# The gate's normalisation spread over seven steps of the first expert, its maximum taken on TensorE, the first expert scaled at its end

**Profile.** How to read it: one execution, slowest core, us unless ns; L and a number is a source line. 1 busy time by engine, 2 the same in 40 slices (tenths; PEclk the granted TensorE clock), 3 DMA queues, 4 the chain that set the end, 5 groups by cost and what they waited for, 6 DMA issues and landing times.

```text
span 1159.6 us, 21721 instructions
## 1 busy us (share of the span) xinstructions
PE 1126.0 (97%) x6929; PEld 1015.5 (88%) x6929; DVE 725.7 (63%) x1463; ACT 507.8 (44%) x1173; POOL 438.1 (38%) x507
## 2 busy tenths in 40 slices
PE   5999999999999789999999999999999999999998
PEld 4777779999999578989989989989899999998997
DVE  5888865345356776567566665665656756666564
ACT  4787866566566323323333233333332333323331
POOL 4777740000032414434334344252442534434331
PEclk9999999999999989999999999999999999999999
DMA  4512122002001002011110111111101111011002
GB/s 108 172 38 68 34 73 73 0 1 74 1 0 56 19 9 64 20 55 55 37 54 18 54 54 36 54 42 48 46 27 54 54 36 54 18 54 55 19 7 75
DMA packets 62126, 52.78 MB, mean 46 GB/s; under 512 B 32256, under 2 KB 49664, under 8 KB 62080
## 3 DMA queue, kind: packets, MB, share of 16 engines
q1 hardware_dynamic: 62080, 52.20, 14.7%
HBM read 49.83 MB, written 2.36 MB: 45 GB/s over the span
## 4 chain that ended last, share of the span: by engine, by line
PE 90%; DVE 5%; issue 3%; POOL 1%; SPq 1%; ACT 0%; DMA 0%; DVEq 0%; POOLq 0%; ACTq 0%
PE ps_y L1391 39%; PE ps_h L1391 26%; PE ps_g L1391 17%; PE ps_o L1391 3%; PE ps_s L1391 2%; PE ps_p L1420 1%; PE ps_o L1432 1%; POOL prob L519 1%; DVE xbl L956 1%; DVE nrm_e L996 0%; DVE zl L1163 0%; DVE negmax L1013 0%; DMA beta_all<-in_beta_dram 0%; DVE nrm L992 0%; DVE xl L956 0%
## 5 line engine op out<-in xcount | busy, mean ns | idle before, releaser
L828 ACT ACTIVATE zh<-h 128x256 fp32r<-128x256 f32 (+1 forms) x256 | 112.2, 444 | 340.2 <-POOL h L590 129.8
L1391 PE MATMUL ps_y<-w2c_h,zh 128*128 128x512 f32 x512 | 202.8, 396 | 0.0
L1391 PE MATMUL ps_y<-w2c_l,zh 128*128 128x512 f32 x512 | 202.6, 396 | 0.0
L1391 PE MATMUL ps_y<-w2c_h,zl 128*128 128x512 f32 x512 | 200.0, 391 | 0.0
L585 POOL TENSOR_TENSOR h<-u,p 128x256 f32<-128x256 f32 (+1 forms) x64 | 56.9, 890 | 363.0 <-DVE u L1140 355.9
L1163 DVE SCALAR_TENSOR_TENSOR zl<-h,zh 128x256 fp32r<-128x256 f32 (+1 forms) x256 | 172.1, 677 | 9.0 <-ACT zh L828 8.8
L1391 PEld LDWEIGHTS ps_y<-w2c_h,zl 128*128 128x128 f32 x512 | 96.7, 189 | 22.0
L1281 DVE SCALAR_TENSOR_TENSOR acc<-ps_y,weight,acc 128x512 f32<-128x512 f32 x120 | 88.0, 743 | 40.1 <-PE ps_y L1391 40.1
L1391 PEld LDWEIGHTS ps_y<-w2c_h,zh 128*128 128x128 f32 x512 | 96.8, 189 | 13.5
L1391 PEld LDWEIGHTS ps_y<-w2c_l,zh 128*128 128x128 f32 x512 | 97.0, 189 | 11.8
L590 POOL TENSOR_TENSOR h<-h,p 128x256 f32<-128x256 f32 (+1 forms) x64 | 60.8, 949 | 97.5 <-DVE h L1151 97.5
(11 more groups left out here) (205 smaller groups left out, 3083.7 us busy)
## 6 DMA issues: line engine op xcount, KB each, us to landing
rc<-in_moe_w_dram SPq DMA_DIRECT2D x64, 512.0 KB, 3.7
raw<-in_moe_w_in_dram SPq DMA_DIRECT2D x2, 2048.0 KB, 8.4
raw<-in_moe_w_out_dram SPq DMA_DIRECT2D x2, 2048.0 KB, 11.2
out_dram<-acc SPq DMA_DIRECT2D x9, 256.0 KB, 2.0
q_nat<-in_q_dram SPq DMA_DIRECT2D x16, 128.0 KB, 2.4
k_nat<-in_k_dram SPq DMA_DIRECT2D x16, 128.0 KB, 2.4
v_nat<-in_v_dram SPq DMA_DIRECT2D x16, 128.0 KB, 2.4
z_nat<-in_z_prev_dram SPq DMA_DIRECT2D x8, 64.0 KB, 2.9
```

Source lines behind the costliest of these rows:

```text
L828: act.activation(z_place(u, quarter, 0), rows, ACT.Relu).then_inc(e_hi, 1)
L1391: last = pe.matmul(dst, a[x], b[y], start=start and i == 0, stop=stop and i == 2)
```

**Timings so far.**

| what | us |
|---|---|
| median of 3 runs | 1161.59 (1160.53 to 1162.7) |
| the profiled execution, whole | 1161.71 |
| its span, first to last instruction | 1159.6 |
| TensorE busy in the span | 1126.0 (97%) |
| VectorE / ScalarE / GpSimd busy | 725.7 / 507.8 / 438.1 |
| mean granted clock of TensorE | 0.994 |

**Computes.**

```python
logits = x @ w_gate                      # 1152 x 8
logits = logits - logits.max()
P = np.exp(logits)
for _ in range(8):
    P /= P.sum(1, keepdims=True) + 1e-09
    P /= P.sum(0, keepdims=True) + 1e-09
    P *= N / E
for e in range(E):
    h = np.maximum(x @ w1[e], 0.0)
    ye = h @ w2[e]
    out += P[:, e:e + 1] * ye
```

**Change tried.**

1. The maximum over the partitions is taken by TensorE: a transpose of the 128 maxima into one row of `bank_sk`, a `tensor_reduce` of that row with the sign turned on VectorE, and a product of ones with that one number, which puts it on all partitions. The GpSimd instruction goes.
2. The low parts of the tokens that step 2 needs (`tokens_lo`, seven of them) were ahead of step 0 on VectorE. Three stay there, four are spread over step 0.
3. The exponential moves behind two `relu_hi` on ScalarE. `sk_rows(0)` moves to the end of step 0. The rounds are placed by a table, `SK_AT`, in steps 1 to 6, which go into the second half of the first expert, and their column sums go into unused columns of bank a (after P7) or bank c (after T2). So the column sum waits also for the reader of that bank, and the next P1 or P5 for the round that reads the sum.
4. Both halves of the first expert are summed unweighted (a copy, then an add), at the same places as in every other half. Nine ScalarE instructions multiply the sum by the first column of `weight`, in step 3 of the second half and step 0 of the third. The adds of later experts wait for them (`scaled`).
5. In ScalarE's program the second expert is written out, and the loop starts at the third.

```diff
+    SK_AT = [(1, "T2"), (2, "P7"), (2, "T2"), (3, "T2"), (4, "P7"), (4, "T2"), (5, "T2"), (6, "P7")]
+        sums_at = lambda it: (bank_a if SK_AT[it][1] == "P7" else bank_c)[:, 384:384 + NTT * E]
...
-            pool.wait_ge(g_max, 1)
-            pool.partition_all_reduce(sk_max[:, 1:2], sk_max[:, 0:1], P, ROPS.max).then_inc(g_max, 1)
...
+            def scale_first(s, u, tiles):
+
+                for k in tiles:
+                    i = k if u == 3 else TA + k
+                    act.wait_ge(sk, 8 * SK)
+                    act.wait_ge(z_drained, ZT + i + 1)
+                    act.activation(acc[:, i, :], acc[:, i, :], ACT.Copy, scale=weight[:, i, 0:1]).then_inc(scaled, 1)
...
+                        if scales:
+                            scale_first(s, u, range(0, 2))
                         relu_hi(V, v, "21")
+                        if scales:
+                            scale_first(s, u, range(2, TA if u == 3 else TB))
...
                 if first and half == 0:
-                    dve.tensor_scalar(here, y, weight[:, i, 0:1], None, ALU.mult).then_inc(z_drained, 1)
-                else:
+                    dve.tensor_copy(here, y).then_inc(z_drained, 1)
+                elif first:
+                    dve.wait_ge(z_drained, ZT * (s - 1) + i + 1)
+                    dve.tensor_tensor(here, y, here, ALU.add).then_inc(z_drained, 1)
+                else:
+                    if half == 0 and k == 0:
+                        dve.wait_ge(scaled, TA if u == 1 else ZT)
...
-                            sk_step(0)
+                            tokens_b(6)
+                        if first and (U, "P7") in SK_AT:
+                            sk_step(SK_AT.index((U, "P7")))
...
+                        if first and (U, "T2") in SK_AT:
+                            sk_step(SK_AT.index((U, "T2")))
                         if drains:
                             drain_z(e, half, u, 2, first)
                         relu_lo(V, v, "21")
...
                     elif name == "P1":
                         pe.wait_ge(h11_done, U)
+                        if isinstance(s, int) and (U - 2, "P7") in SK_AT:
+                            pe.wait_ge(sk, 8 * SK_AT.index((U - 2, "P7")) + 5)
...
                         if start:
-                            pe.wait_ge(sk, 8 * SK)
+                            pe.wait_ge(g_exp, 1)
...
-            def column_sums(it):
+            def column_sums(it, U):
+
+                if SK_AT[it][1] == "P7":
+                    pe.wait_ge(h11_done, U + 2)
+                else:
+                    pe.wait_ge(t12_done, U + 2)
                 pe.wait_ge(sk, 8 * it + 4)
-                pe.matmul(bank_sk[:, P:P + NTT * E], ones[:, :], weight[:, :, :].rearrange("p t e -> p (t e)"),
+                pe.matmul(sums_at(it), ones[:, :], weight[:, :, :].rearrange("p t e -> p (t e)"),
...
-            SUMS = {(0, "T1"): 0, (0, "T2"): 1, (0, "P4"): 2, (0, "T3"): 3,
-                    (1, "P5"): 4, (1, "P7"): 5, (1, "T1"): 6, (1, "T2"): 7}
```

More of the change, by code:

```diff
@@ L65, in build @@
     SK = 8
+    SK_AT = [(1, "T2"), (2, "P7"), (2, "T2"), (3, "T2"), (4, "P7"), (4, "T2"), (5, "T2"), (6, "P7")]
+    assert len(SK_AT) == SK
     SCALE = D ** -0.5
@@ L294, in build @@
         g_max = sem("g_max")
+        g_row = sem("g_row")
+        g_all = sem("g_all")
         g_exp = sem("g_exp")
@@ L297, in build @@
         sk_sum = sem("sk_sum")
+        scaled = sem("scaled")
         xa_sum, xa_hi, xa_lo = sem("xa_sum"), sem("xa_hi"), sem("xa_lo")
@@ L904, in expert @@
                         new = u >= 2 and not final
+                        scales = isinstance(s, int) and (s, u) in ((1, 3), (2, 0))
                         if new:
@@ L921, in expert @@
                             weights2_hi(s, 1)
+                        relu_hi(V, v, "22")
+                        relu_hi(V, v, "12")
                         if start and u == 0:
@@ L925, in expert @@
                                            bias=sk_max[:, 2:3]).then_inc(g_exp, 1)
-                        relu_hi(V, v, "22")
-                        relu_hi(V, v, "12")
+                        if scales:
+                            scale_first(s, u, range(0, 2))
                         relu_hi(V, v, "21")
+                        if scales:
+                            scale_first(s, u, range(2, TA if u == 3 else TB))
             expert(0, True, False)
-            with act.Fori(1, E - 1) as e:
+            expert(1, False, False)
+            with act.Fori(2, E - 1) as e:
                 expert(e, False, False)
@@ L1227, in _, with tokens_b @@
             relu_lo(0, 0, "21")
-            for x in XORDER:
+            def tokens_b(x):
                 tokens_lo(x, 2 * NA, NB, xbh, xbl, xbs, xb_sum, xb_hi, xb_lo)
+            for x in range(3):
+                tokens_b(x)
             W = weight[:, :, :]
@@ L1250, in sk_cols @@
                 dve.wait_ge(sk, sk_at(it, 3))
-                dve.tensor_reduce(sk_col[:, 0, :], bank_sk[:, P:P + NTT * E].rearrange("p (t e) -> p e t", e=E),
+                dve.tensor_reduce(sk_col[:, 0, :], sums_at(it).rearrange("p (t e) -> p e t", e=E),
                                   AX.X, ALU.add).then_inc(sk, 1)
@@ L1290, in expert @@
                         new = u >= 2 and not final
-                        drains = u in (1, 3) and not (start and u == 1)
+                        drains = u in (1, 3)
                         if final and u == 3:
@@ L1303, in expert @@
                             dve.tensor_reduce(sk_max[:, 0:1], bank_sk[:, 0:NTT * E], AX.X, ALU.max).then_inc(g_max, 1)
-                            dve.wait_ge(g_max, 2)
-                            dve.tensor_scalar(sk_max[:, 2:3], sk_max[:, 1:2], -1.0, None, ALU.mult).then_inc(g_max, 1)
-                        if start and u == 1:
-                            sk_step(4)
+                            tokens_b(3)
                         if drains:
@@ L1313, in expert @@
                         if start and u == 0:
-                            sk_rows(0)
-                        if start and u == 1:
-                            sk_step(5)
+                            dve.wait_ge(g_row, 1)
+                            dve.tensor_reduce(sk_max[0:1, 1:2], bank_sk[0:1, 2 * P:3 * P], AX.X, ALU.max, negate=True)\
+                                .then_inc(g_max, 1)
+                            tokens_b(4)
                         if u == 3 and not final:
@@ L1326, in expert @@
                         relu_lo(V, v, "22")
-                        if start and u == 1:
-                            sk_step(6)
                         if start and u == 0:
-                            sk_step(1)
+                            dve.wait_ge(g_all, 1)
+                            dve.tensor_copy(sk_max[:, 2:3], bank_sk[:, 3 * P:3 * P + 1]).then_inc(g_max, 1)
+                            tokens_b(5)
                         result_21(V, v)
                         relu_lo(V, v, "12")
-                        if start and u == 1:
-                            sk_step(7)
-                        if start and u == 0:
-                            sk_step(2)
+                        if first and (U, "T2") in SK_AT:
+                            sk_step(SK_AT.index((U, "T2")))
                         if drains:
@@ L1340, in expert @@
                         if start and u == 0:
-                            sk_step(3)
-                        if start and u == 1:
-                            dve.wait_ge(sk, 8 * SK)
-                            for k in range(3):
-                                drain_z(e, half, u, k, first)
+                            sk_rows(0)
                         if u in (1, 3):
@@ L1533, in hidden2 @@
                         pe.wait_ge(t12_done, U)
+                        if isinstance(s, int) and (U - 2, "T2") in SK_AT:
+                            pe.wait_ge(sk, 8 * SK_AT.index((U - 2, "T2")) + 5)
                     if name == "P2":
@@ L1635, in expert @@
                                 t_.then_inc(g_tok, 1)
-                            if start and (u, piece) in SUMS:
-                                column_sums(SUMS[u, piece])
+                            if start and u == 0 and piece == "P7":
+                                pe.wait_ge(g_max, 1)
+                                pe.transpose(bank_sk[0:1, 2 * P:3 * P], sk_max[:, 0:1], ident[:, :]).then_inc(g_row, 1)
+                            if start and u == 0 and piece == "P3":
+                                pe.wait_ge(g_max, 2)
+                                pe.matmul(bank_sk[:, 3 * P:3 * P + 1], ones[0:1, :], sk_max[0:1, 1:2],
+                                          start=True, stop=True).then_inc(g_all, 1)
+                            if first and (4 * s + u, piece) in SK_AT:
+                                column_sums(SK_AT.index((4 * s + u, piece)), 4 * s + u)
             expert(0, True, False)
```

1 line of the change is left out of this document (removed).

**After the run.** The edit saved 1.0% of the run time.

The changed kernel takes 1149.62 us (median; 1149.34 to 1149.89), the kernel before beside it 1161.51. The ratio is 0.9897, with a 95% interval of 0.988 to 0.9914, so 11.9 us are gone. The forecast was 1151.2 with a range of 1146.5 to 1155.5. The span of the profiled execution fell from 1159.6 to 1147.7 us.

A forecast was written before the change was run, and what follows sets the result against it. TensorE, busy 97% of the span, was taken as the bound. 17.3 us going less 6.9 coming back made 10.4 us less, a run of 1151.2 us, range for 8 in 10 1146.5 to 1155.5.

The forecast's parts named there:

- The stake: All that is peculiar to the third stage's first half: 66.68 us against 47.20 in the second, so 19.48 us.
- the chain's waits: TensorE's waits for the normalisation's column sums on VectorE, 9.3 us in four, start of third stage; all in steps 0, 1 go.
- the three slow stretches: First half: three stretches of about 3.4 us at half clock behind waits of 2 us and more; 5.1 us lost, all go.
- What can go: First half: 12.5 us of waiting plus 5.1 of slow clock, less 0.3 for two new small products: 17.3 us.
- What comes back: New TensorE waits in steps 1 to 5 from rounds on VectorE, longer beside GpSimd: 6.9 us, bounds 1.5 and about 10.
- The GpSimd instruction was on no other path: Step 0: claimed that GpSimd's instruction for the maximum over the partitions held up nothing else; no size given.
- Rounds that cost little: Rival: rounds stay at 1.83 us on VectorE, only 1.5 us come back, a run of 1145.9 us; chance 0.14.
- New gaps that slow the clock: Rival: two or three of seven smaller TensorE gaps bring slow stretches, 3.4 to 5.1 us more, 1155.5 us; chance 0.17.
- the slower rival: Rival: seven rounds delay TensorE in full, each step blocking the next, 28 us back against 17.3: 1172 us; chance 0.03.
- Costed at nothing: Nine ScalarE scalings, 0.6 us each, unweighted reads and added waits on `sk` were taken to cost no time.

**Why the prediction was right, and where it wasn't.**

- *The stake and its parts.* The 19.48 us peculiar to the first half were read rightly; all of the chain's waits and the three slow stretches went, as said. One kind of term was mis-sized: what a small product costs TensorE. Around the column sum of step 1 the next product starts 0.15 us later than it would, and its own successor 0.08 later, so it costs 0.23 us and not 0.15. Counted the same way the nine transposes cost 0.85 us rather than 0.65, and the two new products 0.12 and 0.50, 0.6 rather than 0.3. What can go was then 19.48 - 0.85 - 8 x 0.23 - 0.6 = 16.2 us rather than 17.3.
- *What comes back: the step that failed by size.* 6.9 us were forecast, 4.3 came, counted by how much later than usual a matmul starts (0.16 to 0.27 us more than the idle time that the rows list):

| gap ahead of | forecast | less column sums | measured |
|---|---|---|---|
| T0 of step 2 | 1.1 | 0.9 | 0.73 |
| column sum of step 2 | 0.2 | 0 | 0 |
| T0 of step 3 | 1.9 | 1.4 | 1.14 |
| column sum of step 3 | 0.3 | 0.3 | 0.13 |
| T0 of step 4 | 0.9 | 0.7 | 0.50 |
| column sum of step 4 | 1.4 | 1.2 | 1.07 |
| T0 of step 6 | 1.1 | 0.9 | 0.71 |

The third column is what I left out. A step that gets a round also gets its column sum on TensorE, 0.23 us, which moves everything behind it on TensorE and so gives VectorE that much more time; two of them in step 2. That is 1.5 us of the 2.6. The rest are rounds somewhat shorter than taken: 2.50 for 2.7 in step 1, 2.25 for 2.4 in step 2. The second of step 2 took 2.89 for 2.9, those of steps 3 and 4 1.84 and 1.83.
- *The sum.* 16.2 - 4.3 is 11.9, as measured, and 11.5 within the two halves. Counted from the rows after alone, the two halves take 51.84 + 50.58 - 2 x 47.20 = 8.0 us more than two ordinary ones: 4.3 of gaps, 2.1 of column sums (those behind a gap cost up to 0.33), 0.85 of transposes and 0.6 of new products, which leaves 0.2. That the forecast was only 1.6 us off is in part luck: it took too much going by 1.1 us and too much coming back by 2.6. Its first two halves, 52 to 53 and 51 us, came out at 51.84 and 50.58.
- *"The GpSimd instruction was on no other path"* was wrong, although the total doesn't show it, since the instruction goes. The trace of before had the 7.12 us hole in GpSimd's rows; I read it as idle. By this step the changed kernel with the maximum left on GpSimd should take some 1151 us too, and it takes 1158.0: the forecast holds only because the change takes the instruction out.
- *The rivals.* Rounds that cost little: no, 3.3 us are GpSimd's. New gaps that slow the clock: not in the kernel after, whose clock is 1.00 from 386 us on; the price named for it, 3.4 us at half speed, was right where it happened, 3.6 us at 0.53. No step chained into the next, as the slower rival wanted: in step 3, behind the largest gap, the column sum waits 0.13 us.
- *Costed at nothing.* ScalarE's scalings of the sum, the first two of step 3 (columns as above):

```profile
486.54 1.32 ACT L875 ACTIVATE acc<-acc,weight 128x512 f32<-128x512 f32 x2
```

0.66 us each for 0.6 taken, and the third half takes 47.20 us with ScalarE busy 19.46: hidden. The second expert written out costs nothing that shows, and no run tests it by itself.

**What to carry to other kernels.**

Where a serial chain shares an engine with work that feeds the bottleneck, put each link behind what the bottleneck waits for, not ahead of it, and not beside a long two-input GpSimd instruction: that was worth another 3.4 us here. Count the link's own work on the bottleneck engine too, since it gives slack back. And test the parts of a change in a square, each with and without the other: here each alone looked like 3 us, and together they were 12.

**What the runs showed that I had not expected.**

- `partition_all_reduce` on GpSimd, shown with 0.4 to 1.7 us, had 5.5 to 5.8 us of "issue" ahead of it and kept the engine from starting anything for 7.1 to 7.6 us behind it, in three kernels.
- A VectorE instruction of 0.23 us was held for 2.14 us by one of GpSimd.
- Eight instructions more on VectorE, outside the loop, cost 22.6 us inside it, with clock and waits together; one of 2.00 us cost nothing there.
- Half speed followed a gap of 2.4 us and five of 2.7 to 2.9 us in one kernel, and did not follow one of 2.8 us in another.
